# Uneven step sizes, and the third unit, the router and eight weight pieces moved into the first step

## The edit

The loop over pairs of steps is written out, and the nine steps have 2, 2, 2 and six times 3 units. Before the first step stand two units and two weight pieces; the third unit, the router's product and the other eight pieces go into the first step, and each later step carries the next step's two or three units at the gv blocks that `stages` gives. The router's partial products now go to three groups of 32 PSUM partitions, and a constant matrix `fold` sums and turns them. In the prologue, alpha is loaded ahead of q and k, the constants come in two parts, and products without use (`keep_warm`) fill some of TensorE's waits.

```diff
+SIZES = [2, 2, 2, 3, 3, 3, 3, 3, 3]
+STEPS = len(SIZES)
+FIRST_OF = [sum(SIZES[:i]) for i in range(STEPS + 1)]
...
+        LANDING = ("a", "b", "d", "e", "a", "b", "d", "e", "d", "e")
+        LANDING_FREE = (0, 0, 0, 0, 1, 2, 3, 4, 7, 8)
...
+        def stages(i):
+
+            if i == 0:
+                at = ((2, 4, 6), (7, 9, 11))
+            elif SIZES[i + 1] == 2:
+                at = ((1, 3, 5), (7, 9, 11))
+            elif SIZES[i] == 2:
+                at = ((0, 1, 3), (4, 5, 7), (8, 9, 11))
+            else:
+                at = ((1, 2, 3), (5, 6, 7), (9, 10, 11))
+            return {k: (units_ahead(i)[n], stage) for n, ks in enumerate(at) for stage, k in enumerate(ks)}
+
+        STAGES = [stages(i) for i in range(STEPS - 1)] + [{}]
+        ROUTER_AT = {0: (0, 1), 1: (2, 3)}
+        FOLD_AT = 3
+        ROUTER_SPLIT_AT = 6
+        EARLY_PIECES = 2
+        PIECE_AT = {1: 2, 2: 3, 3: 4, 5: 5, 7: 6, 8: 7, 10: 8, 11: 9}
...
         def steps(eng, step):
 
-            step(0, 0, FIRST)
-            with eng.Fori(0, BODIES - 1) as b:
-                for h, units in enumerate(body_units(b)):
-                    step(2 * b + h + 1, 1 - h, units)
-            for h, units in enumerate(body_units(BODIES - 1)):
-                step(2 * (BODIES - 1) + h + 1, 1 - h, units)
-            step(STEPS - 1, 1, None)
+            for i in range(STEPS):
+                step(i, i % 2)
...
             for k in range(KC):
-                mm = pe.matmul(router_b[n % 2][0:2 * EXPERTS, 0:OUT_PIECE * P], wr_sb[:, k, :],
-                               y1[:, :, P * k:P * k + P], start=(k == 0), stop=(k == KC - 1))
+                mm = pe.matmul(router_b[n % 2][TILE * k:TILE * (k + 1), 0:OUT_PIECE * P], wr_sb[:, k, :],
+                               turned_at(n)[:, :, P * k:P * k + P], start=True, stop=True)
             mm.then_inc(router_ready, 1)
...
             for f in range(FC):
                 n, j = divmod(f, OUT_PIECE)
-                mm = pe.transpose(router_rows_b[:, 2 * EXPERTS * f:2 * EXPERTS * (f + 1)],
-                                  router_turned(n)[:, P * j:P * j + P], ident[0:2 * EXPERTS, 0:2 * EXPERTS])
+                for t in COLUMN_TILES:
+                    mm = pe.matmul(router_rows_b[t, 2 * EXPERTS * f:2 * EXPERTS * (f + 1)],
+                                   router_turned(n)[:, P * j + t.start:P * j + t.stop], const("fold")[0:KC * TILE, :],
+                                   start=True, stop=True)
...
+                            mm = pe.matmul(gv_bank(k)[w][:, cols], wp[:, w, k, kc, :], xp[:, h, kc, cols],
                                            start=(kc == 0 and n == 0), stop=(kc == KC - 1 and n == 2))
                     mm.then_inc(ready, 1)
-                if units and 1 <= k <= 9:
-                    n, stage = divmod(k - 1, 3)
-                    b, c = units[n]
-                    if stage == 0:
+                if first and k in ROUTER_AT:
+                    if k == 0:
+                        pe.wait_ge(wr_in, 16)
+                    for n in ROUTER_AT[k]:
+                        pe_router(pe, n)
+                if first and k == FOLD_AT:
+                    pe_turn_router(pe)
+                if k in STAGES[i]:
+                    (b, c), stage = STAGES[i][k]
+                    if stage == SCORES:
                         pe_scores(pe, b, c)
                         pe_turn_k(pe, b, c)
...
+                load_alpha(0)
+                load_qk(0)
+                load_alpha(1)
+                sp.dma_start(con[:, 0:FIRST_CONSTS], consts[:, 0:FIRST_CONSTS]).then_inc(consts_in, 16)
+                load_values(sp, 0, 0)
+                load_qk(1)
+                sp.dma_start(con[:, FIRST_CONSTS:], consts[:, FIRST_CONSTS:]).then_inc(rest_in, 16)
+                load_values(sp, 0, 1)
+                load_piece(0)
+                load_piece(1)
+                sp.wait_ge(scores_ready, 1)
+                load_unit(sp, 0, 2)
                 sp.dma_start(wr_sb[:, :, :], wr).then_inc(wr_in, 16)
...
+                for n in range(OUT_PIECES):
+                    load_turned(n)
+                load_piece(2)
+                load_piece(3)
+
+                def sp_step(i, h):
+                    if i == 0:
+                        load_unit(sp, 0, 3)
+                        load_piece(4)
+                        load_piece(5)
+                        load_qka(sp, 0, 4)
+                        load_piece(6)
+                        load_values(sp, 0, 4)
+                        load_piece(7)
+                        load_piece(8)
+                        load_piece(9)
+                        return
...
+                alphas = (unit[:, 0, 0, 2, :], unit[:, 0, 0:2, 2, :])
+                squares = (ident, con[:, 0:2 * P])
+                keep_warm(WARMING, alphas)
                 pe.wait_ge(consts_in, 16)
                 pe_scores(pe, 0, 0)
                 pe_turn_k(pe, 0, 0, early_tr_b)
-                pe.wait_ge(wr_in, 16)
-                pe_router(pe, 0)
-                for c in range(STEP_T):
-                    pe_values(pe, 0, c, early=True)
-                    if c + 1 < STEP_T:
-                        pe_scores(pe, 0, c + 1)
-                        pe_turn_k(pe, 0, c + 1, early_tr_b)
-                    pe_router(pe, c + 1)
-                    pe_turn_x(pe, 0, c, early_xt_b)
-                pe_turn_router(pe)
+                keep_warm(2, squares)
+                pe_values(pe, 0, 0, early=True)
+                keep_warm(3, squares)
+                pe_scores(pe, 0, 1)
+                pe_turn_k(pe, 0, 1, early_tr_b)
+                pe_turn_x(pe, 0, 0, early_xt_b)
+                keep_warm(2, squares)
+                pe_values(pe, 0, 1, early=True)
+                keep_warm(6, squares)
+                pe_turn_x(pe, 0, 1, early_xt_b)
```

More of the change, by code:

```diff
@@ L22 @@
 STEP_N = STEP_T * P
-STEPS = UNITS // STEP_T
+SIZES = [2, 2, 2, 3, 3, 3, 3, 3, 3]
+STEPS = len(SIZES)
+FIRST_OF = [sum(SIZES[:i]) for i in range(STEPS + 1)]
+assert FIRST_OF[STEPS] == UNITS and SIZES[-1] == STEP_T == max(SIZES)
 SLOT = 2 * P
@@ L82, in constants @@
     put("eps", 1e-6)
+    put("fold", (row < KC * TILE) & (row % TILE == np.arange(2 * EXPERTS)))
     return c
@@ L115, in build @@
         consts_in = sem("consts_in")
+        rest_in = sem("rest_in")
+        alpha_in = [sem(f"alpha_in{n}") for n in range(2)]
         qka_in = [sem(f"qka_in{n}") for n in range(2)]
@@ L118, in build @@
         piece_in = [sem(f"piece_in{n}") for n in range(10)]
-        turned_in = sem("turned_in")
+        turned_in = [sem(f"turned_in{n}") for n in range(4)]
         router_ready = sem("router_ready")
@@ L330, in landed, with unit_at, vals_at, tiles_of_step @@
             return 16 * (CHUNKS // 2 * b + c // 2 + 1)
[L332 to L339, removed]
+        def unit_at(b, c):
+            return unit[:, c % 2, :, :, :]
+        def vals_at(b, c):
+            return vals[:, c % 2, :]
+        def tiles_of_step(i):
+            return slice(0, SIZES[i])
+        def columns_of_step(i):
+            return slice(0, P * SIZES[i])
+        def units_ahead(i):
+            return [divmod(u, CHUNKS) for u in range(FIRST_OF[i + 1], FIRST_OF[i + 2])] if i + 1 < STEPS else None
+        def place_in_step(b, c):
+            u = un(b, c)
+            i = max(i for i in range(STEPS) if FIRST_OF[i] <= u)
+            return i % 2, u - FIRST_OF[i]
+        SCORES, VALUES, TURN = range(3)
+        def stages(i):
[14 more added lines that the diff above has]
+        PIECE_AT = {1: 2, 2: 3, 3: 4, 5: 5, 7: 6, 8: 7, 10: 8, 11: 9}
+        def stores_before(i, t):
+            return sum(SIZES[j] > t for j in range(i))
         def following(b, c):
@@ L385, in pe_values @@
                 if not early:
[L387 to L390, removed]
+                    pe.wait_ge(xnt_ready, u)
+                    if u == 2:
+                        pe.wait_ge(router_out, 1)
                 elif u:
@@ L499, in project @@
                         if first:
-                            pe.wait_ge(piece_lo, GV_PIECES + OUT_PIECES)
+                            pe.wait_ge(router_lo, 1)
+                    if first and t == 0 and k % OUT_PIECE == 0:
+                        pe.wait_ge(piece_lo, GV_PIECES + k // OUT_PIECE + 1)
                     if t == 0 and k in (0, FC - 2, FC - 1):
                         pe.wait_ge(hid_ready, FC * i + max(k + 1, FC - 2))
-                    for n, (hp, wp) in enumerate(passes(hid_hi, hid_lo, wo_hi, wo_lo)):
+                    for n, (hp, wp) in enumerate(passes(hidden(hid_hi, i), hidden(hid_lo, i), wo_hi, wo_lo)):
                         mm = pe.matmul(to[:, 0:WIDE], hp[:, k, P * t:P * t + P], wp[:, k, :],
@@ L506, in project @@
                 mm.then_inc(y1_ready, 1)
-            for t in range(STEP_T):
+            for t in range(SIZES[i]):
                 project(t)
@@ L556, in act_y1 @@
         def act_y1(act, i, t):
[L558 to L564, removed]
```

(120 more changed lines are left out.)

312 lines of the change are left out of this document (151 added, 161 removed).

## What the kernel has to compute

```python
# 4 batches x 8 heads x 768 tokens, head size 48; 3072 tokens x 384 afterwards
for t in range(S):                       # gated linear attention
    state = alpha[:, :, t, :, None] * state + einsum('bhd,bhe->bhde', k[:, :, t], v[:, :, t])
    y[:, :, t] = einsum('bhd,bhde->bhe', q[:, :, t], state)
...
xn = x / rms * rms_g                     # x: y as 3072 rows of 384
x1 = silu(xn @ w_gate) * (xn @ w_val) @ w_out          # 384 -> 1536 -> 384
...
logits = x1 @ moe2_w_gate                # 8 experts, the best one of each row
h = maximum(x1[mask] @ w1[e], 0)         # 384 -> 1024 -> 384
out[mask] = gate_w * sigmoid(x1 @ w_output_gate)[e] * (h @ w2[e])
```

## Baseline

| | before |
|---|---|
| median of 3 runs, us | 886.26 (881.87 to 886.51) |
| profiled execution: its time, its span, us | 884.55, 882.6 |
| mean granted TensorE clock | 0.989 |
| PE busy (matmul) | 853.8 us, 97% |
| DVE, ACT, POOL busy | 521.3 (59%), 321.2 (36%), 279.5 us (32%) |
| chain that ended last | PE 92% (gv products 33%, projection 18%), the rest under 1.5% each |
| PE busy from 0 to 20, 20 to 40, 40 to 60 us | 10.99, 12.71, 19.77 us |
| DMA from 0 to 20, 20 to 40, 40 to 60 us | 317, 222, 129 GB/s |

### One profiled run, no edit

The page is one execution under the profiler, slowest core; times in us unless marked ns, Lnnn a source line. Parts: engine busy times, 40 slices in busy tenths (PEclk is TensorE's granted clock), DMA queues, the critical chain, the costliest instruction groups (busy, mean ns, idle before and its releaser), DMA issues.

```text
span 882.6 us, 19028 instructions
## 1 busy us (share of the span) xinstructions
PE 853.8 (97%) x7924; PEld 818.8 (93%) x7924; DVE 521.3 (59%) x1057; ACT 321.2 (36%) x539; POOL 279.5 (32%) x279
## 2 busy tenths in 40 slices
PE   5689999999999999999999999999999999999997
PEld 3489999998999999899999999999999999999997
DVE  6688247337518508607716615839868767767762
ACT  2244223213213303313313312237357656555742
POOL 3445315315404504503513411230233314132301
PEclk9799999999999999999999999999999999999999
DMA  8633103103202202201200000084667657666720
GB/s 314 252 118 128 45 11 109 46 1 86 80 3 82 83 1 73 87 5 45 85 35 11 29 1 28 1 351 168 232 227 305 263 229 277 250 262 247 312 94 23
DMA packets 23628, 110.31 MB, mean 125 GB/s; under 512 B 3482, under 2 KB 11694, under 8 KB 18676
## 3 DMA queue, kind: packets, MB, share of 16 engines
q1 hardware_dynamic: 19428, 98.03, 30.7%
q0 software_dynamic: 3968, 10.84, 3.3%
q10 hardware_dynamic: 144, 0.20, 0.1%
HBM read 99.59 MB, written 10.83 MB: 125 GB/s over the span
## 4 chain that ended last, share of the span: by engine, by line
PE 92%; issue 1%; DVE 0%; POOL 0%; ACT 0%; POOLq 0%
PE bank L474 33%; PE bank L504 18%; PE bank L1222 15%; PE bank L1179 12%; PE bank L1198 3%; PE bank L366 2%; PE bank L410 2%; PE bank L405 1%; PE bank L1159 1%; PE bank L374 1%; PE bank L396 1%; PE bank L428 1%; PE bank L1207 1%; PE bank L1145 0%; PE bank L1128 0%
## 5 line engine op out<-in xcount | busy, mean ns | idle before, releaser
L474 PE MATMUL bank<-xnt_hi,wgv_hi 128*128 128x384 f32 x576 | 199.7, 347 | 0.6 <-issue 0.3
L828 POOL TENSOR_TENSOR hid_lo<-h,hid_hi 128x384 fp32r<-128x384 f32 x96 | 99.6, 1038 | 307.0 <-ACT hid_hi L567 297.4
L474 PE MATMUL bank<-xnt_hi,wgv_lo 128*128 128x384 f32 x576 | 193.8, 336 | 0.0
L474 PE MATMUL bank<-xnt_lo,wgv_hi 128*128 128x384 f32 x576 | 193.2, 335 | 0.0
L741 DVE TENSOR_TENSOR sig<-bank,sig 128x384 f32<-128x384 f32 x96 | 53.1, 553 | 184.5 <-ACT sig L571 181.4
L474 PEld LDWEIGHTS bank<-xnt_hi,wgv_hi 128*128 128x128 f32 x576 | 108.7, 189 | 2.8 <-issue 0.7
L474 PEld LDWEIGHTS bank<-xnt_lo,wgv_hi 128*128 128x128 f32 x576 | 108.9, 189 | 0.0
L474 PEld LDWEIGHTS bank<-xnt_hi,wgv_lo 128*128 128x128 f32 x576 | 108.5, 188 | 0.0
L1580 POOL DMA_INDIRECT out<-ey,row_token x31 | 41.7, 1345 | 207.9 <-DVE ey L1499 196.2
L571 ACT ACTIVATE sig<-bank 128x384 f32<-128x384 f32 x96 | 47.3, 492 | 148.8 <-PE bank L474 148.8
L504 PE MATMUL bank<-wo_hi,hid_lo 128*128 128x400 f32 x288 | 99.5, 345 | 0.0
(11 more groups left out here) (196 smaller groups left out, 1575.9 us busy)
## 6 DMA issues: line engine op xcount, KB each, us to landing
w_raw<-w SPq DMA_DIRECT2D x38, 1536.0 KB, 9.8
unit<-qka SPq DMA_DIRECT2D x24, 768.0 KB, 5.0
x_rows<-y SPq DMA_DIRECT2D x24, 192.5 KB, 3.3
vals<-v SPq DMA_DIRECT2D x24, 192.0 KB, 2.5
y<-wo_turned SPq DMA_DIRECT2D x4, 576.0 KB, 4.2
landing<-wg SPq DMA_DIRECT2D x3, 768.0 KB, 6.9
landing<-wv SPq DMA_DIRECT2D x3, 768.0 KB, 8.0
landing<-wo SPq DMA_DIRECT2D x3, 576.0 KB, 3.9
```

The lines of the kernel that those rows point to most:

```text
L474: mm = pe.matmul(gv_bank(k)[w][:, 0:STEP_N], wp[:, w, k, kc, :], xp[:, h, kc, :], start=(kc == 0 and n == 0), stop=(kc == KC - 1 and n == 2))
L828: pool.tensor_tensor(hid_lo[:, k, :], h32[:, k % 2, :], hid_hi[:, k, :].bitcast(F32), ALU.subtract)\
```

## A guess before measuring

TensorE, busy 853.8 of 882.6 us, was taken to set the time. About 9 us from the earlier start, 2 us from the loop, less 1 us for a boundary: about 10 us less, 876 us, range 868 to 884.

## On the chip

Run time went down by 1.2%.

The changed kernel takes 873.81 us (median of 4 runs, 873.22 to 874.3) against 886.38 us (median of 4, 881.87 to 888.73): a ratio of 0.9877, with a 95% interval of 0.984 to 0.9913. The profiled execution took 873.22 us with a span of 871.4 us, 11.2 us shorter than the span before.

The account below looks back on a forecast made before the run.

Parts of the forecast that it names:

- the early start: Prologue: with two units instead of three and no router ahead, the first gate product starts at about 28 us, not 44.76 us.
- What comes back: First step: moved work returns as TensorE time, third unit about 4 us, router products 2.1 us, fold products about 1.5 us.
- The 4 us for waits on weight pieces: First step: allowance of 4 us, since nearly all weight pieces now arrive and are split inside a shorter step.
- the prediction's own sum: Prologue and first step: start, returned work and waits make 39.6 us against about 48.7 us open, a gain of about 9 us.
- Narrow steps: Steps of two units: 648 products at 0.108 us take 70 us against 75 us for 432 wide ones; counted as zero.
- The extra step boundary: Between steps: one more boundary costs perhaps 1 us.
- two gaps of 1.8 us: Loop over steps: writing it out may remove two 1.8 us issue gaps on TensorE; counted as 2 us.
- The feared other side: First step starves on eight pieces, narrow blocks wait for VectorE: 15 us of new waits, 891 us; slower given 0.08.

## Looking back

### Why the prediction was right in its sum and wrong in some of its terms

The prediction was 876 us, in a range of 868 to 884 us, about 10 us less than before; measured were 873.81 us, 12.6 us less than the four runs beside it and 9.8 us less than a longer series of the kernel before (883.58 us, 19 runs). The gain has two main causes. Moving the third unit's attention behind the first gate product is the larger: with it put back ahead, the otherwise changed kernel took 881.89 us, 8.1 us more. That kernel also has eight more useless products, which by an estimate from its trace account for about 2 us of it at most. The written-out loop is the other: with that alone the kernel before took 879.27 us against 883.58 us, 4.3 us less. The two add up to 12.4 us: the whole gain by the four runs, 2.6 us more than the whole by the longer series. So the rest of the change nets nothing or costs a little. No run had the early start with steps of three units throughout, so what the uneven sizes are worth in themselves is not shown.

**The early start was right.** The prediction put the first gate product at about 28 us instead of 44.76 us; it came at 25.55 us, 19.2 us earlier. With the third unit put back ahead it came 12.75 us later, with the router's products put back 1.3 us later. Part of the 19.2 us is the clock, which the prediction did not count for the prologue: without the thirteen useless products of the prologue the kernel took 876.27 us, 2.5 us more, with a granted clock of 0.65 just ahead of the first gate product instead of 1.00, and the product itself 2.0 us later. The Trainium skill says in "TensorE: Matmul & The Clock Gate", section "What's actually happening", that the throttled clock is the default and activity releases it; that run agrees, with 0.65 against 1.00.

**What comes back was priced well.** For the unit the prediction had 4 us of TensorE time and for the router 3.6 us. The traces have 1.5 us for scores, 1.8 us for values and about 0.5 us for the turn, and two router groups of 1.42 us with a fold of 0.93 us, 3.8 us. But moving the router was worth nothing in itself: with its products put back ahead of the first gate product the kernel took 872.87 us, 0.9 us less. There they delay the first gate product by only 1.3 us, since they fill a wait of 1.27 us, and in the profile the first projection ended 2.7 us earlier than with the router in the first step.

**The 4 us for waits on weight pieces were too few, and such waits did not come as forecast.** The first step takes 56.9 us from its first gate product to its last projection product, and its work at the measured spacings is 50.4 us: 25.7 for gate and value products, 13.1 for projection (72 at 0.182 us), 7.8 for two units, 3.8 for the router. By this count 6.5 us are lost in it, against 3.5 us in the first step of the kernel before, and another 1.2 us in the third step. The largest part is a wait of 2.67 us for GpSimd's `hid_lo` (the low part of a hidden block) ahead of the first projection, followed by ten products at half clock, 1.5 us; two short waits are 0.7 us, and the other 1.6 us were not taken apart. TensorE has no wait that ends with a piece. GpSimd had the input of this `hid_lo` 4.0 us before it started it, and first did the next unit's scaled keys and queries (`khat`, `qhat`), for which it waited on VectorE. The pieces have an indirect part: `hid_lo` took 1.85 us while VectorE split a piece beside it, and 0.73 to 0.79 us in the second step, where no piece is split. Splitting five pieces one block earlier left the wait at 2.67 us and made the kernel 3.2 us slower; another piece then stood at the same place. How much of the wait a split elsewhere or another order in GpSimd's queue would save is open.

With these numbers the prediction's own sum comes out nearly as forecast: 25.6 us to the first gate product, 3.9 us for the unit, 3.8 us for the router and 6.5 us lost make 39.8 us, where it had 39.6 us. The product came 2.4 us earlier than it said, and 2.5 us more were lost behind it; that these two cancel is luck. The same count gives 44.8 and 3.5, 48.3 us, for the kernel before, so 8.5 us are gained there.

**Narrow steps are not free.** The prediction took 0.108 us for a product of 256 columns, from a count of 37 products in a window of 4 us, and called the difference zero. That count includes products that only reach into the window; 34 start in it, which is 0.118 us each. The spacing in the changed kernel is 0.119 us, so 648 narrow products take 77.1 us where 432 wide ones took 75.0 us: 2.1 us. The extra step boundary, put at 1 us, costs nothing that shows: the second step takes 46.7 us, and its work adds up to 46.6 us. The 8.5 us gained up to there, less 2.1 us for narrow products and 1.2 us lost in the third step, leave 5.2 us; 5.1 us were measured at the end of six units.

**The loop was worth 4.6 us in the trace, not 2 us.** The prediction counted two gaps of 1.8 us, at half their size out of caution. With the gaps in them, three steps took 1.9, 0.7 and 2.1 us more than the 68.6 us that a step takes without them, 4.7 us against 3.5 us in the two gaps. The gaps stood in the middle of a run of products that waited for nothing, at the same place of the loop's body in each of its two passes, 140 us apart. Writing out the loop removed them with no other change; the new spacing of the units had no part in it, since with the old spacing the changed kernel took 873.93 us. What in the loop makes the gap is not shown. The trace has one hint: in both gaps a transfer of 16 KB of instructions was under way when TensorE stopped (212.2 to 213.2 us with the gap from 212.9 to 214.6 us, 352.3 to 353.3 us with the gap from 352.8 to 354.5 us). The written-out kernel has such a transfer in the same stage too (211.9 to 212.9 us) and no gap.

So 8 us were forecast from the first six units and 5.1 us came, 2 us from the loop and 4.6 us came, and 1.5 us came from a steadier clock in the second mixture, which was not forecast and is not shown to be owed to the change: with the units of the wide steps at other blocks and the mixture untouched, the clock there fell to 0.91 as before. The errors cancelled: that the number came out so near is luck. The feared other side, 15 us of waits in a first step short of VectorE, was the right place at less than half the price: in the changed kernel's trace VectorE has no pause over 0.3 us from 52 to 68 us, and the first step loses 6.5 us in all.

### What to carry to other kernels

Work that is a chain of short waits ahead of the first large product is cheap behind it: the same unit cost 12.75 us of delay in front, about 2 us of which may be its useless products, and 5.9 us inside the step. Look at the idle time of the limiting engine that no semaphore explains, and at steps of a loop that differ in length: here they were worth 4.6 us in the profile, against 5.1 us from the rebuilt prologue and first steps, and writing the loop out was enough. When a step is loaded with extra work, look at what stands ahead of the needed operation in its own engine's queue and at what runs beside it, not only at the engine that is busiest. Work that fills a wait is cheap where the wait is: put back ahead, the router's products delayed the first gate product by 1.3 us, less than half of their 2.8 us.

### What the runs showed of the hardware

A product of fp32r with 256, 384 and 400 columns at full clock starts 0.119, 0.1735 and 0.182 us after the one before, so a column costs 0.465 ns at 256 columns, 0.452 at 384 and 0.455 at 400: about 3% more in the narrowest. In a loop, TensorE stood still for 1.7 and 1.8 us in the middle of products without a wait; the same instructions written out ran through. GpSimd's subtraction of 128x256 elements (`hid_lo`) took 0.73 to 0.79 us in the second step and 1.85 us beside a VectorE subtraction of 128x1152 elements that ran for 1.78 us.
